# Attention kernel, float32, one core: the block with the reciprocals is turned in the third run of a pair's blocks, and its DMAs stand ahead of the keys and queries in the queue

### What is the reference?

```python
def _attn_ref(q, k, v):
    scores = scale * np.matmul(q, k.transpose(0, 1, 3, 2))
    scores = np.where(block_i >= block_j, scores, -1000000000.0)      # blocks of 64
    scores = scores - np.max(scores, axis=-1, keepdims=True)
    attn = np.exp(scores)
    attn = attn / (np.sum(attn, axis=-1, keepdims=True) + 1e-09)
    return np.matmul(attn, v).astype(np.float32)
```

### What was edited?

The block with the reciprocals becomes the fifth of the eight groups (`WITH_INVERSES`), turned between the groups of blocks 5 and 6; block 8's other four parts become the last group. `keep_back` of the pair before goes ahead of the maximum of block 6, right behind `keep_front`. In SyncE's queue the reciprocals' DMAs of a pair stand ahead of the loads of keys and queries; the wait for `keep_back` of the pair before moves from the DMA out to the DMA in.

```diff
-GROUPS = ((0, 1), (2, 3), (4,), (5,), (6,), (7,), (8,), (8,))
+GROUPS = ((0, 1), (2, 3), (4,), (5,), (8,), (6,), (7,), (8,))
+WITH_INVERSES = 4
+GROUP_OF = (0, 0, 1, 1, 2, 3, 5, 6, 7)
...
             def inverses_out(it, s):
-                if later(it) or s:
-                    sp.wait_ge(x_back_done, pair + XB_FREE)
-                sp.wait_ge(pt_ready, turn_count(it, s, 7) + 1 + PT_FREE)
+                if pair:
+                    sp.wait_ge(spread_in, pair * 32)
+                sp.wait_ge(pt_ready, turn_count(it, s, WITH_INVERSES) + 1 + PT_FREE)
...
             def inverses_in(it, s):
-                sp.wait_ge(inverse_out, (it * 2 + s) * 16 + 16)
+                if pair:
+                    sp.wait_ge(x_back_done, pair + XB_FREE)
+                sp.wait_ge(inverse_out, pair * 16 + 16)
...
             for n in range(PAIRS):
+                inverses_out(*divmod(n, 2))
+                inverses_in(*divmod(n, 2))
                 if n + 3 < PAIRS:
                     keys(*divmod(n + 3, 2))
-                inverses_out(*divmod(n, 2))
                 if n + 4 < PAIRS:
                     queries(*divmod(n + 4, 2))
-                inverses_in(*divmod(n, 2))
...
# TensorE, turn
-                if g == 7:
+                if g == WITH_INVERSES:
                     pe.wait_ge(rinv_done, it * 2 + s + 1)
...
# TensorE, step
-                for gs, js in (((0, 1), (0, 1, 2, 3)), ((2, 3), (4, 5)), ((4, 5), (6, 7)), ((6, 7), (8,))):
+                for gs, js in (((0, 1), (0, 1, 2, 3)), ((2, 3), (4, 5)), ((4, 5, 6), (6, 7)), ((7,), (8,))):
...
# VectorE, step
                     if j == 5 and before:
                         keep_front(*before)
-                    if j == 7 and before:
                         keep_back(*before)
...
# ScalarE, exponentials
-                act.wait_ge(t_ready, turn_count(it, s, 7 if j == 8 else max(j - 2, j // 2)) - 7 + T_FREE)
+                act.wait_ge(t_ready, turn_count(it, s, GROUP_OF[j]) - 7 + T_FREE)
...
# ScalarE, step
-                for js, gs in (((0, 1, 2, 3), (2, 3)), ((4, 5), (4, 5)), ((6, 7), (6, 7)), ((8,), (0, 1))):
+                for js, gs in (((0, 1, 2, 3), (2, 3, 4)), ((4, 5), (5, 6)), ((6, 7), (7,)), ((8,), (0, 1))):
```

More of the change, by code:

```diff
@@ L259, in inverses_in @@
             def inverses_in(it, s):
-                sp.wait_ge(inverse_out, (it * 2 + s) * 16 + 16)
+                pair = it * 2 + s
+                if pair:
+                    sp.wait_ge(x_back_done, pair + XB_FREE)
+                sp.wait_ge(inverse_out, pair * 16 + 16)
                 for h in range(2):
@@ L376, in turn @@
                     blocks = [(j, b) for b in range(g + 1) for j in GROUPS[g]]
-                elif g < 6:
-                    blocks = [(g + 2, b) for b in range((g + 2) // 2 + 1)]
+                elif g == WITH_INVERSES:
+                    blocks = [(8, 4)]
                 else:
-                    blocks = [(8, b) for b in (range(4) if g == 6 else (4,))]
+                    blocks = [(GROUPS[g][0], b) for b in range(min(GROUPS[g][0] // 2 + 1, 4))]
                 for n, (j, b) in enumerate(blocks):
@@ L808, in keep_turned @@
                     act.wait_ge(pv_done, pair * 2 + PV_FREE)
-                if g == 7 and (later(it) or s):
+                if g == WITH_INVERSES and (later(it) or s):
                     act.wait_ge(inverse_out, pair * 16)
@@ L815, in keep_turned @@
                     src = PS[:, 5, 0:4 * P].rearrange("p (b x) -> p b x", b=2)
-                elif g < 7:
-                    j = g + 2
+                elif g == WITH_INVERSES:
+                    dst, src = PT[:, 26 * P:27 * P], PS[:, 4, 0:P]
+                else:
+                    j = GROUPS[g][0]
                     first, by = (j, 4) if j < 6 else (8 + j, 3)
@@ L821, in keep_turned @@
                     src = PS[:, 4 + g % 2, 0:P * n].rearrange("p (b q) -> p b q", b=n)
-                else:
-                    dst, src = PT[:, 26 * P:27 * P], PS[:, 5, 0:P]
                 nc.scalar.copy(dst, src).then_inc(pt_ready, 1)
```

### Where does the old version spend its time?

One profiled execution on the slowest core, in us unless ns is written; L12 is line 12 of the kernel. 1 busy time (PEld: TensorE's weight loads), 2 busy tenths in 40 slices (PEclk: granted clock), 3 DMA queues, 4 the chain that ended last, 5 costly groups with the idle time before them and its releaser, 6 DMA issues.

```text
span 798.3 us, 13566 instructions
## 1 busy us (share of the span) xinstructions
PE 781.8 (98%) x5002; PEld 686.9 (86%) x5002; DVE 316.2 (40%) x626; ACT 261.6 (33%) x660; POOL 207.3 (26%) x170
## 2 busy tenths in 40 slices
PE   7999999999999999999999999999999999999998
PEld 4555555579898989898989889999999999999998
DVE  4454566644545545454571632212312123121211
ACT  5777888853232323332204212201102011020110
POOL 0344355533434444444348900000000000000000
PEclk9999999999999999999999999999999999999999
DMA  6556566531000000000044000000000000000001
GB/s 202 167 172 192 187 183 182 163 99 36 0 0 0 0 0 0 0 0 0 0 158 160 0 0 1 1 1 39 0 30 10 0 39 0 29 10 0 39 0 39
DMA packets 26223, 42.70 MB, mean 53 GB/s; under 512 B 3664, under 2 KB 15184, under 8 KB 26192
## 3 DMA queue, kind: packets, MB, share of 16 engines
q1 hardware_dynamic: 26192, 42.29, 16.5%
HBM read 37.49 MB, written 4.79 MB: 53 GB/s over the span
## 4 chain that ended last, share of the span: by engine, by line
PE 81%; DMA 8%; DVE 4%; issue 3%; ACT 2%; SPq 1%; DVEq 0%; ACTq 0%
PE PS L338 74%; DMA SPREAD<-inverse 4%; DMA inverse<-PT 3%; PE PS L383 2%; PE PS L364 2%; DVE XSL L713 1%; PE PS L511 1%; PE PS L411 1%; ACT PT L824 1%; DVE NMAX L567 1%; ACT PR L799 1%; DMA QR<-in_qT 1%; DVE XSH L711 1%; PE PS L397 1%; SPq L263 1%
## 5 line engine op out<-in xcount | busy, mean ns | idle before, releaser
L915 ACT ACTIVATE HH<-PS 128x384 fp32r<-128x384 f32 x72 | 35.5, 493 | 239.0 <-PE PS L338 239.0
L338 PE MATMUL PS<-UH,C_HI 128*128 128x384 f32 x288 | 96.2, 334 | 0.0
L338 PE MATMUL PS<-UL,C_HI 128*128 128x384 f32 x288 | 96.2, 334 | 0.0
L338 PE MATMUL PS<-UH,C_LO 128*128 128x384 f32 x288 | 96.2, 334 | 0.0
L338 PE MATMUL PS<-HH,C_LO 128*128 128x384 f32 x288 | 96.2, 334 | 0.0
L338 PE MATMUL PS<-HH,C_HI 128*128 128x384 f32 x288 | 96.2, 334 | 0.0
L338 PE MATMUL PS<-HL,C_HI 128*128 128x384 f32 x288 | 96.2, 334 | 0.0
L765 DVE SCALAR_TENSOR_TENSOR HL<-PS,HH 128x384 fp32r<-128x384 f32 x72 | 40.2, 558 | 120.1 <-ACT HH L915 120.1
L567 DVE TENSOR_REDUCE NMAX<-PS 128x1 f32<-128x64 f32 (+2 forms) x144 | 63.4, 485 | 54.7 <-PE PS L364 54.4
L799 ACT ACTIVATE PR<-PS,NMAX 128x64 f32<-128x64 f32 (+2 forms) x144 | 75.3, 534 | 25.2 <-DVE NMAX L567 24.9
L383 PEld LDWEIGHTS PS<-IDF,PR 128*128 128x128 f32 x400 | 43.2, 141 | 35.5 <-ACT PR L799 21.3
(11 more groups left out here) (96 smaller groups left out, 1513.4 us busy)
## 6 DMA issues: line engine op xcount, KB each, us to landing
KR<-in_kT SPq DMA_DIRECT2D x15, 576.0 KB, 4.2
C_RAW<-in_w_c SPq DMA_DIRECT2D x2, 3072.0 KB, 10.7
QR<-in_qT SPq DMA_DIRECT2D x16, 320.0 KB, 3.7
SPREAD<-inverse SPq DMA_DIRECT2D x32, 144.0 KB, 3.1
VB<-in_v SPq DMA_DIRECT2D x16, 256.0 KB, 3.2
out<-XU SPq DMA_DIRECT2D x5, 768.0 KB, 3.3
WKR_RAW<-in_w_kr SPq DMA_DIRECT2D x8, 384.0 KB, 3.9
WV_RAW<-in_w_v SPq DMA_DIRECT2D x8, 256.0 KB, 4.4
```

Of the source, the lines that this page charges most:

```text
L338: last = nc.tensor.matmul(o, a, b, start=start and i == 0, stop=stop and i == n - 1)
L915: nc.scalar.activation(HH[:, f, :], PS[:, f % 3, 0:TILE], ACT.Relu).then_inc(h_hi, 1)
```

### How long did it take before?

| | us |
|---|---|
| median of 3 runs | 798.45 (797.33 to 798.52) |
| profiled execution, its own time | 800.1 |
| span of its profile | 798.3 |
| TensorE busy | 781.8 (98%) |
| VectorE busy | 316.2 (40%) |
| ScalarE busy | 261.6 (33%) |
| GpSimd busy | 207.3 (26%) |

### What did the forecast say?

In the attention, VectorE's waits on SPREAD (16.8 us, 11.9 after `keep_back`) were the bound, with TensorE capping the gain at 3.5 to 6.4 us; 798.45 - 4.5 = 794.0 us, 790.5 to 798.0 in 8 cases of 10.

### Did it help?

Change in run time: -0.41%.

| | before | changed |
|---|---|---|
| median, us (lowest to highest, 6 runs each) | 798.31 (797.33 to 799.76) | 794.87 (794.04 to 795.05) |
| ratio, 95% interval | 1 | 0.9959 (0.9945 to 0.9973) |
| profiled execution, its own time / span, us | 800.1 / 798.3 | 794.4 / 792.6 |

The change is worth 3.4 us, 0.41%. The two profiled spans differ by more, 5.7 us, because the profiled execution of before was a long one, 1.8 us above the median. The kernel before scatters by 2.4 us from run to run, the changed one by 1.0 us.

What follows compares the result with a forecast made beforehand.

Steps and rivals of the forecast that it cites:

- VectorE's wait for the spread reciprocals: In the attention, VectorE's multiplication by the reciprocals holds back the next maxima, exponentials and scores: 16.8 us in 14 steps.
- The passing on of the gain: Behind the attention TensorE is full, so a shorter attention should shorten the whole kernel.
- turning the reciprocals' block early: In the attention, the DMA out can start at about 100, 4.4 us sooner, so the waits on SPREAD should vanish.
- `keep_back`'s 0.35 us ahead of the maximum of block 6: Added cost on VectorE in each of 14 steps, leaving 11.9 us of the 16.8 us for VectorE's chain alone.
- 4.5 us taken: Gain from 20 to 160 us, taken between 3.5 and 6.4 us because the waits vanish in the best window too.
- the best window: 80 to 100 us, TensorE busy 19.57 of 20 us; all steps as dense would gain 3.5 us.
- The other way out that was named: TensorE's work covered the SPREAD waits; `keep_back` and the reciprocals' copy count: 803.3 us; chance 0.09 of slower by over 0.2%.

### Why was the prediction right, and where its reason was not?

The time was forecast at 794.0 us, 790.5 to 798.0; it was 794.87 us, against 798.31 us before. The forecast gain was 4.5 us, the measured one 3.4 us.

**That VectorE's wait for the spread reciprocals sets the length of a step: right.** With that wait taken out of the kernel before, its grouping and its order of the queue kept (the division by the row sums left out), it took 794.02 us, a ratio of 0.9959, the same as the change. In the trace of the changed kernel the 16.8 us of waits on SPREAD in 14 steps are gone, and the attention ends 5.68 us sooner; the rest of the span is 624.6 us in both. The passing on of the gain, forecast because TensorE is full behind the attention, held to the last tenth.

**That the gain comes from turning the reciprocals' block early, so that their DMA out starts 4.4 us sooner: the events came as forecast, but they are not the cause that was claimed.** Counted from the start of the scores of blocks 6 and 7, the DMA out started 4.1 us sooner (3.99 us behind them at 104.33 before, 0.15 us ahead of them at 96.48 after), and the reciprocals landed a median of 2.5 us before VectorE used them. (The 4.4 us were themselves a little too much: a DMA that waits for turns ending at 100.41 could by those rows gain 3.9 us at most.) But the early turn brings nothing by itself: with it and the old order of the queue the kernel took 799.09 us, a ratio of 1.0009. Nor is the early start needed: with the DMA out held back to its old moment and all else as changed, the kernel took 794.60 us, a ratio of 0.9964, and with the old grouping and the new order alone 794.29 us, a ratio of 0.9957.

The main cause of the measured 3.4 us is the new order of SyncE's queue, in which the load of a pair's keys (576 KB) no longer stands ahead of the small DMA that takes the reciprocals out (4.5 KB). The order ends VectorE's wait in either of two ways. With the block turned late, as before, the small DMA lands sooner: behind the keys' load, issued a median of 1.42 us ahead, it landed after 2.5 us, and with only that load moved behind the reciprocals' DMAs it landed after 1.23 us (median). That kernel took 794.36 us, a ratio of 0.9969 with an interval that overlaps the change's. With the block turned early, as in the change, the order lets the small DMA start 4.1 us sooner. It doesn't land quicker there: with loads of values or weights issued in the 3 us ahead of it, it took a median of 3.3 us. The forecast gave the order of the queue no term, and its time held all the same because the change brings the new order along. That part is luck; the wait that the forecast started from is not. The trace of before had a hint: in the step at 155.20, with no load issued in the 4 us ahead, the DMA out landed in 1.2 us.

```profile
151.01 0.43 SPq L272 DMA_DIRECT2D WV_RAW<-in_w_v  x1
155.20 0.30 SPq L256 DMA_DIRECT2D inverse<-PT  x1
156.41 1.09 SPq L263 DMA_DIRECT2D SPREAD<-inverse  x2
```

**The two halves of the change overlap rather than add.** The early turn alone can't start its DMA sooner while the keys' load stands ahead, as that load waits for the last scores of the pair ahead, 40.5 us in 13 steps. In the kernel with the early turn and the old order the DMA out started 1.0 us sooner against the keys and landed 1.1 us later. The Trainium skill, "DMA: Bandwidth & Descriptors", section "Anatomy of one DMA — SWDGE (gpsimd) path", says that DMA engines do not wait on semaphores, the issuing sequencer does before dispatch; those 40.5 us on SyncE's sequencer agree. What the early turn adds to the new order is margin: from landing to use there are 2.5 us (median) in the changed kernel, and 0.6 us with the new order alone. In the profiled executions 0 us of waiting on SPREAD are left with both halves, and 6.1 us in 4 steps with the new order alone. The medians of the times don't tell the two apart.

**That `keep_back`'s 0.35 us ahead of the maximum of block 6 costs something: no cost can be told.** With `keep_back` put back behind the maximum of block 7 the kernel took 795.06 us, a ratio of 0.9967 (0.9955 to 0.9980), against 0.9959 of the change. VectorE has room there: once the reciprocals are early, it waits for TensorE's scores in front of the maxima of 6 and 7 (0.54 us in the step at 97.65).

**The size: 4.5 us taken, between 3.5 us (if every step became as dense as the best window) and the 6.4 us that TensorE stood idle from 20 to 160 us; 3.4 us measured.** The 3.4 us between the medians are near the lower figure, but not for its reason: from 20 to 160 us TensorE's idle time fell from 6.4 to 1.1 us, denser than that window. Between the profiled executions the gain was 5.7 us, since the profiled execution of before was itself 1.8 us above its median. And TensorE's busy time isn't a fixed amount from which a gain can be worked out: from 20 to 160 us it is 138.87 us after the change and 136.71 us in the kernel with only the keys moved, though their spans are 792.6 and 792.1 us and the instructions nearly the same in number (1374 and 1371). Why isn't settled; the profile models the ends of matmuls. The other way out that was named, that TensorE's own work covered the waits all along, fell with the 794.02 us of the kernel without the wait.

### What carries over to other kernels?

Where a small DMA round trip lies on the path, look first at what the same queue issued in the microsecond or two ahead of it, and put large prefetches that have steps of slack behind it; here that was the order of four lines, and by the medians worth as much as together with the regrouping. A DMA that is issued earlier can be held up by other loads, so read its landing again after the change: here it went from 2.5 to 3.3 us. When a change has two halves, run each alone: here one half gave all, the other nothing without the first. Compare medians with medians: a profiled execution sat 1.8 us from the median here.

### What did the runs show of the hardware?

- A 4.5 KB DMA from SBUF to DRAM lands, seen by the next issue of its own queue, after 1.2 us with nothing issued in the last 3 us ahead, after a median of 2.5 us with a 576 KB load issued 1.4 us ahead, and 3.6 us with it 0.43 us ahead. In the changed kernel, with loads of values (288 KB) or weights (640 KB) in the last 3 us, it is 3.3 us. The Trainium skill, "DMA: Bandwidth & Descriptors", section "Queues, rings and completion order", says that each SDMA engine consumes descriptors in ring order; the medians agree with that, though no run here tells it from transfers that share bandwidth.
- The times scattered more where the reciprocals landed late or just in time: by 2.4 us over six runs before, 2.4 us over six with the new order alone, 2.3 us over ten with only the keys' load moved, and 1.0 us over six after. With the wait taken out it was 0.9 us over five. These are few runs each.
- TensorE's busy time in the profile isn't a fixed amount: two orders of the same matmuls differ by 2.2 us of busy time in 140 and by 0.5 us in span.
